# Reordering the first four attention tiles of a fused linear-attention and feed-forward kernel

## What was changed

The token rows of an early tile come in one transfer (two with v) in place of three (six), ahead of the transposed r and k. The decay columns and u come on ScalarE's queue. The score matrices of the early tiles have plain instead of half-swapped order, so that eight matmuls replace sixteen for each tile. Each half of a mask waits for its own half of the diagonal. The fourth tile has its own banks (4 and 7) and its diagonal is shared by GpSimd and ScalarE. Each state update has its own bank. VectorE's, ScalarE's, GpSimd's and TensorE's early orders change; the first `w1_lo` moves from VectorE to GpSimd; the fifth tile's scores go to banks 7 and 6, and two waits of block 0 fall away. Eighteen dummies at the start become 26; of the later dummies, eleven stay.

```diff
-WARM, WARM_WAIT, WARM_LAST = 18, 4, 6
+WARM, WARM_WAIT, WARM_FIRST_OUTPUT = 26, 3, 5
...
-            return ((5, 6), (0, 1), (2, 3), (5, 6))[j] if early(i) else (7, HB0 + j % 2)
+            return ((5, 6), (0, 1), (2, 3), (4, 7))[j] if early(i) else (7, 6) if isinstance(i, int) and i == J else (7, HB0 + j % 2)
...
-            return ps[:, 7, 0:PAIRS * D] if early(i) else ps[:, 5, 2 * C:2 * C + PAIRS * D]
+            return ps[:, (5, 6, 2, 4)[j], 0:PAIRS * D] if early(i) else ps[:, 5, 2 * C:2 * C + PAIRS * D]
...
 (SyncE)
+                if early(i):
+                    sp.dma_start(mine[:, 0:2], rows[:, 0:2]).then_inc(ld_rkv[j], 16)
+                    return
...
-            sp.wait_ge(init_dve, 1)
-            for half in range(2):
-                sp.dma_start(w_col[half * HB:half * HB + D, 0, :], w_cols[half]).then_inc(ld_w, 16)
+            load_rows(0, 0)
             sp.wait_ge(init_dve, 2)
-            load_tile(0, 0)
+            load_rk(0, 0)
+            load_rows(1, 1)
             sp.wait_ge(pool_ready, 1)
-            load_tile(1, 1)
+            load_rk(1, 1)
+            load_rows(2, 2)
             sp.wait_ge(pool_ready, 2)
-            load_tile(2, 2)
             load_v(0)
-            load_tile(3, 3)
+            load_rk(2, 2)
+            load_rows(3, 3)
+            load_rk(3, 3)
...
+            for j in range(2):
+                sp.wait_ge(scores_done, j + 1)
+                load_rk(J + j, j)
...
 (GpSimd)
-            products(0, 0)
-            products(1, 1)
+            for j in range(J):
+                products(j, j)
             decayed(0, 0)
-            products(2, 2)
-            decayed(1, 1)
-            products(3, 3)
             pool.wait_ge(diag_ready, 2 * J - 2)
             pool.wait_ge(early_y_done, 1)
             diagonal(3)
-            decayed(2, 2)
-            decayed(3, 3)
+            decayed(1, 1)
+            pool.wait_ge(w1_hi_done, 1)
+            nc.gpsimd.tensor_tensor(win_lo[:, 0:W1C], raw(0), f32(win_hi[:, 0:W1C]), ALU.subtract).then_inc(w1_lo_done, 1)
+            for j in range(2, J):
+                decayed(j, j)
+            pool.wait_ge(early_y_done, J)
+            nc.gpsimd.memset(attn[:].rearrange("p (a q) n -> p a q n", a=2)[:, :, PAIRS // 2:], 0.0).then_inc(attn_zeroed, 1)
...
 (ScalarE)
             diagonal(0)
+            k_decays()
             diagonal(1)
+            diagonal(2)
             early_copy(0)
+            diagonal(3)
+            early_copy(1)
+            w1_hi(0)
             early_hi(0)
-            diagonal(2)
-            early_copy(1)
+            early_copy(2)
             early_hi(1)
-            w1_hi(0)
-            early_copy(2)
+            early_copy(3)
             early_hi(2)
+            early_hi(3)
             w1_hi(1)
-            early_copy(3)
-            early_hi(3)
             w1_hi(2)
...
 (VectorE)
-                dve.wait_ge(diag_ready, 2 * i + 2)
+                if j == 3:
+                    dve.wait_ge(diag_ready, 2 * i + 2)
...
+                    if j < 3:
+                        dve.wait_ge(diag_ready, 2 * i + 1 + half)
...
+            sum_ruk(0, 0)
             scale(1)
-            sum_ruk(0, 0)
+            sum_ruk(1, 1)
+            mask(0, 0)
             scale(2)
-            mask(0, 0)
-            sum_ruk(1, 1)
+            sum_ruk(2, 2)
+            mask(1, 1)
...
             scale(3)
-            mask(1, 1)
-            sum_ruk(2, 2)
-            early_lo(0)
             sum_ruk(3, 3)
             mask(2, 2)
+            mask(3, 3)
+            early_lo(0)
             update_state(0, 0)
             early_lo(1)
-            mask(3, 3)
+            early_lo(2)
             update_state(1, 1)
-            w1_lo(0)
-            early_lo(2)
+            early_lo(3)
             update_state(2, 2)
-            early_lo(3)
             update_state(3, 3)
+            dve.wait_ge(w1_lo_done, 1)
             w1_lo(1)
             w1_lo(2)
...
 (TensorE)
-                if early(i) and j >= 1:
-                    pe.wait_ge(state_ready, j)
+                if early(i):
+                    pe.wait_ge(y_copied, (1, 1, 3, 4)[j])
+                    pe.wait_ge(xT_lo_done, j % 2)
...
-                    if attention and weights and f == 1:
-                        pe.wait_ge(borrowed_free, 1)
...
-                        pe.wait_ge(g_lo_done, 2)
                         scores_ahead(J, 0)
...
-            def filled(stage, j, n=WARM_WAIT):
-                warm(4, n)
-                stage(j)
-
-            scores(0, 0)
-            filled(lambda j: scores(j, j), 1)
-            filled(lambda j: scores(j, j), 2)
-            filled(early_outputs, 0)
-            filled(early_transposes, 0)
-            filled(early_outputs, 1)
-            filled(early_transposes, 1)
-            update(0, 0).then_inc(att_done, 1)
-            filled(lambda j: scores(j, j), 3)
-            filled(early_outputs, 2)
-            update(1, 1).then_inc(att_done, 1)
-            filled(early_transposes, 2)
-            filled(early_outputs, 3)
-            update(2, 2).then_inc(att_done, 1)
-            early_transposes(3)
-            update(3, 3).then_inc(att_done, 1)
-            warm(4, WARM_LAST)
+            warm(2, WARM_WAIT)
+            scores(1, 1)
+            warm(2, WARM_FIRST_OUTPUT)
+            early_outputs(0)
+            scores(2, 2)
+            warm(6, WARM_WAIT)
+            early_outputs(1)
+            pe.wait_ge(k_decay_ready, 3)
+            scores(3, 3)
+            early_transposes(0)
+            update_early(0)
+            early_outputs(2)
+            early_outputs(3)
+            early_transposes(1)
+            update_early(1)
+            early_transposes(2)
+            update_early(2)
+            early_transposes(3)
+            update_early(3)
             block_of(0, True, True)
```

More of the change, by code:

```diff
@@ L151, in loaded @@
         def loaded(engine, what, i, j):
-            sems, each = ((ld_rk, 32), (ld_rkv, 48))[what]
             if early(i):
-                engine.wait_ge(sems[j], each)
+                engine.wait_ge((ld_rk, ld_rkv)[what][j], (32, 16)[what])
+            elif what == 0:
+                engine.wait_ge(ld_rk[j % 2], (i - j % 2) * 16)
             else:
-                engine.wait_ge(sems[j % 2], (i - j % 2) * (each // 2))
+                engine.wait_ge(ld_rkv[j % 2], (i - j % 2) * 24 - 32)
         SPARE0 = RAW0 + RAW_SLOTS * W1C
@@ L161, in build @@
         early_k_dec = [x2T_flat[:, SPARE0 + H * C:SPARE0 + H * C + H * HB].rearrange("p (h n) -> p h n", n=HB),
-                       y_heads[:].rearrange("p b a (o n) -> p (b a o) n", n=HB)]
+                       y_heads[:].rearrange("p b a (o n) -> p (b a o) n", n=HB),
+                       xT_flat[:, 0:H * HB].rearrange("p (h n) -> p h n", n=HB)]
+        early_k_decay = x2T_flat[:, SPARE0 + H * C + H * HB:SPARE0 + H * C + H * HB + H // 2 * HB].rearrange(
+            "p (h n) -> p h n", n=HB)
         early_y = [xT_flat[:, 640 + n * DM:640 + (n + 1) * DM] for n in range(2)]
@@ L172, in k_dec_of @@
         def k_dec_of(i, j):
-            return early_k_dec[j - 1] if early(i) and j in (1, 2) else k_dec[:]
+            return early_k_dec[j - 1] if early(i) and j else k_dec[:]
         raw2 = rkT[:].rearrange("p a b n -> p a (b n)")
@@ L244, in build @@
         mask_begun, masked = sem("mask_begun"), sem("masked")
+        attn_zeroed = sem("attn_zeroed")
         borrowed_free, diag_begun = sem("borrowed_free"), sem("diag_begun")
@@ L299, in _ @@
         def _(sp):
[L300 to L303, removed]
-                for half in range(2):
-                    sp.dma_start(mine[half * HALF:(half + 1) * HALF, a0:a1, DM // 2:],
-                                 rows[(1 - half) * HALF:(2 - half) * HALF, :, DM // 2:]).then_inc(loaded, 16)
@@ L308, in load_tile, with load_rk @@
-            def load_tile(i, j):
-                buffer = j if early(i) else j % 2
+            def load_rk(i, j):
                 for half in range(2):
                     sp.dma_start(rk_of(i, j)[half * HB:half * HB + D].rearrange("p a n -> p (a n)"),
-                                 rk[bass.ds(i, 1), half].rearrange("a d n -> (a d) n")).then_inc(ld_rk[buffer], 16)
-                load_rows(i, j, 0, 2 if early(i) else 3, ld_rkv[buffer])
+                                 rk[bass.ds(i, 1), half].rearrange("a d n -> (a d) n")).then_inc(
+                                     ld_rk[j if early(i) else j % 2], 16)
@@ new lines, in load_rows @@
+            def load_rows(i, j):
+                mine = rkv_of(i, j)
+                rows = tok[bass.ds(i, 1)].rearrange("a p (w n) -> (a p) w n", n=DM)
+                if early(i):
+                    sp.dma_start(mine[:, 0:2], rows[:, 0:2]).then_inc(ld_rkv[j], 16)
+                    return
+                sp.dma_start(mine[:, :, 0:DM // 2], rows[:, :, 0:DM // 2]).then_inc(ld_rkv[j % 2], 16)
+                for half in range(2):
```

(121 more changed lines are left out.)

## The program it belongs to

```python
# attention with a decayed state, per (batch, head): B, H, S, D = 4, 8, 768, 48
for t in range(S):
    cur = einsum('bhd,bhe->bhde', u[None] * k[t], v[t])
    y[t] = einsum('bhd,bhde->bhe', r[t], state + cur)
    state = w[None, :, :, None] * state + einsum('bhd,bhe->bhde', k[t], v[t])
x = y.transpose(0, 2, 1, 3).reshape(3072, 384)
h = maximum(x @ w_in, 0);  x = (h * h) @ w_out            # 384 -> 2048 -> 384
h = x @ w_in2;             solu = h * softmax(h)          # 384 -> 1024
out = (layernorm(solu) * g_ln) @ w_out2                   # 1024 -> 384
```

## The kernel as it stood

| | us |
|---|---|
| median of three runs | 698.96 |
| lowest, highest | 698.59, 699.45 |
| profiled execution, its own time | 697.85 |
| profiled execution, its span | 696.0 |
| TensorE matmuls busy in the span | 684.4 |
| VectorE, ScalarE, GpSimd busy | 452.0, 277.9, 198.4 |
| TensorE share of the chain that ended last | 92% |

### Profiler output for the unedited kernel

One profiled execution on the slowest core, in us unless ns is written; L12 is line 12 of the kernel. 1 busy time (PEld: TensorE's weight loads), 2 busy tenths in 40 slices (PEclk: granted clock), 3 DMA queues, 4 the chain that ended last, 5 costly groups with the idle time before them and its releaser, 6 DMA issues.

```text
span 696.0 us, 12833 instructions
## 1 busy us (share of the span) xinstructions
PE 684.4 (98%) x4630; PEld 578.5 (83%) x4630; DVE 452.0 (65%) x720; ACT 277.9 (40%) x442; POOL 198.4 (29%) x157
## 2 busy tenths in 40 slices
PE   7989999999999999999999999999989999999998
PEld 5778888888888888888888888888879999999998
DVE  6587776455546667454535534357688888888873
ACT  2543444323242324222333234344355444555553
POOL 8753433034403342144202201000123233222220
PEclk9999999999999999999999999999999999999999
DMA  8735652043302232233303311021144444444441
GB/s 198 215 80 164 159 143 80 13 112 104 92 0 79 79 93 65 52 95 90 79 0 84 89 37 58 1 63 58 41 153 150 169 143 157 163 151 143 143 144 45
DMA packets 62226, 69.37 MB, mean 100 GB/s; under 512 B 5872, under 2 KB 54128, under 8 KB 62192
## 3 DMA queue, kind: packets, MB, share of 16 engines
q1 hardware_dynamic: 60320, 63.99, 31.7%
q10 hardware_dynamic: 1872, 4.92, 2.6%
HBM read 48.70 MB, written 20.19 MB: 99 GB/s over the span
## 4 chain that ended last, share of the span: by engine, by line
PE 92%; DVE 3%; ACT 1%; SPq 1%; POOL 1%; issue 1%; DMA 1%; POOLq 0%
PE ps L953 18%; PE ps L955 17%; PE ps L954 17%; PE ps L1095 13%; PE ps L1140 9%; PE ps L1146 5%; PE ps L1030 3%; PE ps L970 2%; PE ps L1035 2%; PE ps L944 2%; PE ps L948 2%; PE ps L945 2%; PE ps L995 1%; DMA x2T<-rk 1%; PE ps L960 1%
## 5 line engine op out<-in xcount | busy, mean ns | idle before, releaser
L808 DVE SCALAR_TENSOR_TENSOR ps<-ps,relus 128x512 f32<-128x512 f32 x96 | 67.1, 699 | 166.9 <-ACT relus L588 166.9
L588 ACT ACTIVATE relus<-ps 128x512 f32<-128x512 f32 x96 | 57.4, 598 | 259.3 <-PE ps L955 252.8
L953 PE MATMUL ps<-xT_hi,win_hi 128*128 128x512 f32 x270 | 105.2, 390 | 1.0 <-DVE attn L754 1.0
L954 PE MATMUL ps<-xT_lo,win_hi 128*128 128x512 f32 x270 | 105.1, 389 | 0.0
L955 PE MATMUL ps<-xT_hi,win_lo 128*128 128x512 f32 x270 | 105.1, 389 | 0.0
L953 PE MATMUL ps<-g_hi,wout_hi 128*128 128x512 f32 x252 | 100.5, 399 | 0.0
L955 PE MATMUL ps<-g_hi,wout_lo 128*128 128x512 f32 x252 | 98.3, 390 | 0.0
L954 PE MATMUL ps<-g_lo,wout_hi 128*128 128x512 f32 x252 | 98.2, 390 | 0.0
L1095 PE MATMUL ps<-win_hi,xs 128*128 128x512 f32 x288 | 81.5, 392 | 0.0
L469 POOL TENSOR_TENSOR rkT<-rkT,decay 112x1024 f32<-112x1024 f32 x20 | 53.8, 2690 | 94.8 <-DMA rkT<-rk 94.8
L499 POOL TENSOR_TENSOR xs<-x2T,xs 128x384 fp32r<-128x384 f32 x24 | 24.3, 1016 | 171.7 <-ACT xs L630 171.7
(11 more groups left out here) (162 smaller groups left out, 1178.9 us busy)
## 6 DMA issues: line engine op xcount, KB each, us to landing
ln_turned<-rkT SPq DMA_DIRECT2D x22, 512.0 KB, 2.7
rkT<-rk SPq DMA_DIRECT2D x44, 192.0 KB, 3.3
rkv<-tok SPq DMA_DIRECT2D x20, 288.0 KB, 3.9
rkv<-tok SPq DMA_DIRECT2D x40, 144.0 KB, 3.8
xT_hi<-ln_turned SPq DMA_DIRECT2D x44, 128.0 KB, 2.6
xT_lo<-ln_turned SPq DMA_DIRECT2D x44, 128.0 KB, 2.7
out<-rkv SPq DMA_DIRECT2D x24, 192.0 KB, 2.6
x_heads<-y_heads SPq DMA_DIRECT2D x40, 96.0 KB, 2.9
```

Source lines behind the costliest of these rows:

```text
L588: nc.scalar.activation(relu, ps[:, HB0 + f % 2], ACT.Relu).then_inc(relu_done, 1)
L808: nc.vector.scalar_tensor_tensor(out=square, in0=square, scalar=0.0, in1=relu, op0=ALU.max, op1=ALU.mult).then_inc(square_done, 1)
L953: nc.tensor.matmul(out_ap, w_hi, x_hi, start=first, stop=False)
L954: nc.tensor.matmul(out_ap, w_hi, x_lo, start=False, stop=False)
```

## Forecast, written ahead of the run

TensorE was taken to set the time from block 0 on. Gains of 1.8 and 6.5 us, less 0.8 for a wait, plus 1.0 in the first steps make 8.5 us: 690.5 us, range 687.5 to 694.5.

## Timing with the edit

The edit saved 1.2% of the run time.

The changed kernel takes 690.89 us (median of four runs, 688.88 to 691.30) against 698.78 us for the kernel before (median of four): ratio 0.9881, 95% interval 0.9860 to 0.9902, faster by 7.9 us. The profiled execution took 688.88 us and has a span of 687.1 us, where the one of before had 696.0. TensorE's mean granted clock (the share of its full speed that the chip allowed it) was 1.000 in both profiled executions and 0.997 in the other three of the changed kernel, which are the ones near 691 us.

What follows compares the result with a forecast made beforehand.

Steps and rivals of the forecast that it cites:

- when block 0's first matmul starts: End of the early stages: block 0's first matmul near 31.2 us instead of 38.66, 7.5 us earlier.
- TensorE's own queue: First outputs to block 0: outputs, scores, transposes, updates and three dummies take 15.1 us against 21.6, gaining 6.5 us.
- The first outputs were to start 1.8 us earlier: Early chain before the first outputs: they start at 15.3 us instead of 17.10, 1.8 us gained.
- the head sum: First head sum in the early chain: at 10.7 us instead of 12.42, no longer behind the second scaling.
- The wait that was allowed for: TensorE's queue between first outputs and block 0: 0.8 us taken off the gain for one wait.
- One microsecond was to come from block 0's first steps: Behind block 0's first matmul: waits of 0.84 and 1.01 us fall away, 1.0 us counted because of VectorE's weight conversions.
- The strongest way to a slower kernel: Early stages, first steps: late decay columns and masks, few dummies, lower clock; near 702 us; slower by over 0.2%: 0.03.

## Afterwards

### Why the prediction was right

The prediction of 690.5 us (687.5 to 694.5) was right: 690.89 us measured. It rested on when block 0's first matmul starts, 31.2 us forecast and 30.84 us measured, against 38.66 us before. It got there by TensorE's own queue, cleared of most dummies, and that is what the traces show. Two of its terms were off, in opposite directions, and that they nearly cancelled is luck.

**The main cause.** Between the first tile's outputs and block 0, TensorE needed 21.56 us before and 14.39 us after: 7.2 of the 8.9 us by which the profiled spans differ. Thirty-one dummy matmuls are gone from that stretch, 8.4 us of TensorE's queue; the third tile's scores, which now stand in it, take 1.1 us back. The granted clock stayed at 1.00 without these dummies, because the new order and the separate banks leave TensorE almost no wait. Three runs show both halves of that. Sixteen dummies put back into the changed kernel take 3.8 us on the way to block 0 and take back about 3.0 us of the gain (ratio 0.9924 to the kernel before, where the changed kernel has 0.9881). The same kind of dummies taken out of the kernel before, from the first outputs on, make it slower (ratio 1.0042): a wait of 1.24 us and one of 0.66 us drop the clock to half, and block 0 begins at 40.99 us. And the changed kernel with the fourth tile and the state updates in shared banks waits 1.94 us at the fourth tile's scores, the clock falls to half, block 0 begins at 42.34 us, and the kernel takes 701.71 us against 699.42 for the kernel before on the same chip. How much of the waits went by the separate banks and how much by the order, no run separated.

**The first outputs were to start 1.8 us earlier; they start 0.65 us earlier.** This is the mis-sized term. The forecast let the first tile's products on GpSimd start earlier and put the head sum behind them at 10.7 us. The products start later: at 8.75 us, after a wait of 1.41 us for u, where before they started at 8.09 us, after one for the token rows. The sum came at 11.55 us in place of 12.42, because it no longer stands behind VectorE's second scaling. u was on ScalarE's queue before the change too. It is now issued behind the decay columns, at 1.88 in place of 0.97 us, and it landed 6.7 us after its issue, 3.6 before the change. With the old loads put back into the changed kernel it landed after 3.9 us, but then the products waited for the rows until 9.30 us. So the new loads exchanged one wait for another. Whether the rows, now one large transfer that goes out first, are what slows u, no run separated. That the two stand in different queues need not keep them apart: the Trainium skill, "DMA: Bandwidth & Descriptors", "Queues, rings and completion order", says that each DMA engine takes turns between the queues that have work for it. The later landing, 6.7 us against 3.6 and 3.9, would fit that; no run here shows it.

**TensorE's queue behind them was put at 15.9 us, waits included; it took 14.39 us.** The forecast added the durations of the groups, and they overlap: the outputs of the third and the fourth tile are rows of 1.99 and 1.95 us, but start 1.82 us apart. From start to start the four outputs took 7.3 us (forecast 7.8), the transposes and state updates 3.9 (4.4), the three dummies 0.8 (1.0). The two scores took more than forecast, 2.2 us (1.8). The wait that was allowed for, 0.8 us, came to 0.18. Together this is 1.5 us less than forecast, and it covered the 1.15 us by which the first outputs were late.

**One microsecond was to come from block 0's first steps; 1.11 us did.** The waits of 0.84 and 1.01 us vanished, and one of 0.70 us came a step later. These steps hang on the fifth tile's own banks more than the old waits let see: with the banks and waits of before put back into the changed kernel, one run had a wait of 2.50 us for the mask, the clock fell to half for some 3 us, and the stretch grew by 3.7 us. What the move of the first weight conversion to GpSimd adds was not measured by itself.

**The strongest way to a slower kernel was named rightly, but as a mishap of the change.** It was that TensorE's clock falls for want of dummies and the time ends near 702 us. It did not happen: behind the opening dummies the clock was 1.00 in every stretch up to 75 us. It did happen in three variants: with shared banks (701.71 us), and in the kernel before with its dummies taken out from the first outputs on (702.19 us) or behind the opening ones altogether (702.44 us). What the forecast missed is that the dummies were not simply time to be had: they could go only together with the waits. The Trainium skill, "TensorE: Matmul & The Clock Gate", "HAM oscillation — how this bites in real kernels", tells the like of a matmul loop that waits for transfers: its waits between bursts of matmuls put the clock back to its lower level, and the cure is to regroup the work so that TensorE runs on. These traces agree: 0.50 behind the waits of 1.24 and 0.66 us, and 1.00 in the changed kernel, whose longest wait between the first outputs and block 0 is 0.18 us.

### What to carry to other kernels

Dummy matmuls in a chain of short stages do two things: they take time on TensorE's queue, and they hold its clock. So first take out the waits they cover: give each stage its own PSUM bank (PSUM is the memory that TensorE writes to), and order the queue so that a stage whose data is there stands ahead of one that waits. Then take the dummies out, and look at the granted clock in stretches of 1 us. A transfer moved ahead can make another one late, so look which one the first consumer then waits for. When durations are added up along one engine's queue, use the distance from start to start, not the duration of a row.

### What the runs showed of the hardware

The granted clock fell to 0.50, the 1.2 GHz level, after single waits of 1.91 us (kernel before without its later dummies), 1.94 us (changed kernel with shared banks) and 2.50 us (with the fifth tile's old banks), and once after waits of 1.24 and 0.66 us with 0.55 us of transposes between them (kernel before, dummies up to the first outputs). Once fallen it did not come back during the early stages: in the kernel before without its later dummies it was 0.50 from 13 us on, and TensorE, busy for all of 30 to 40 us, stayed at that level until block 0's matmuls, which began at 40.45 us. It came back during block 0's matmuls in all four traces in which it had fallen by then: in the two variants of the kernel before between 42 and 43 us (they began at 40.45 and 40.99 us), with shared banks between 44 and 45 us (they began at 42.34 us), with the fifth tile's old banks between 45 and 46 us (they went on at 40.88 us).

The length of a wait alone did not settle it. With the old loads the clock stayed at 1.00 through waits of 1.36 and 1.69 us. Between 498 and 513 us every trace has a wait of 2.4 to 2.6 us for ScalarE's `g_hi`. In four traces, the kernel before and the changed kernel among them, the clock stayed at 1.00 behind it; in the four others it fell to 0.50 for some 3 us. With the sixteen dummies put back, where it fell, TensorE took 4.46 us from the first matmul behind that wait to the next step, against 3.34 us in the changed kernel. The wait in the kernel before and in the changed kernel, and the stretch of 10 us that holds it in the changed kernel and in the one with dummies put back (the granted clock is the third number from the end):

```profile
PE ps L1140 <- ACT g_hi L646: 2.6, 1, 2.6
...
PE ps L1171 <- ACT g_hi L677: 2.4, 1, 2.4
...
490.00:500.00 10.00, 7.60 (x34) 5.84 (x34) 8.78 (x16) 4.57 (x8) 2.58 (x3) 1.00 0.43 157
...
500.00:510.00 10.00, 7.60 (x32) 7.13 (x32) 9.04 (x15) 5.84 (x11) 2.92 (x3) 0.83 0.31 107
```

The profile's clock reads 1.00 from the first dummy on, but the first dummies did not run at that level. In the changed kernel they start 0.43 us apart until 5.8 us, as block 0's matmuls of the same shape do at 0.50, and 0.23 us apart from 6.2 us on; in the kernel before the change of pace comes at about 4.5 us. So the reading of 1.00 in every stretch holds from about 6 us on.
